# Reordering the TensorE and VectorE steps of the first head pair in a fused attention and channel-mix kernel

**Profiler page.** The page is one execution under the profiler, slowest core; times in us unless marked ns, Lnnn a source line. Parts: engine busy times, 40 slices in busy tenths (PEclk is TensorE's granted clock), DMA queues, the critical chain, the costliest instruction groups (busy, mean ns, idle before and its releaser), DMA issues.

```text
span 775.4 us, 17077 instructions
## 1 busy us (share of the span) xinstructions
PE 763.2 (98%) x6317; PEld 638.6 (82%) x6317; DVE 641.8 (83%) x998; ACT 449.9 (58%) x1049; POOL 453.9 (59%) x357
## 2 busy tenths in 40 slices
PE   7999999999999999999999999999999999999998
PEld 5777777887777887777779999999999999999997
DVE  7887988888989988989997888988778888766655
ACT  4676678777778777778844446452455444333431
POOL 3799999999999999999995113321223421231100
PEclk9999999999999999999999999999999999999999
DMA  8676766676766686724412453124365121512212
GB/s 186 148 174 143 156 156 139 148 173 144 156 154 139 149 177 143 174 50 128 100 55 82 126 134 109 55 95 137 77 166 139 55 68 55 177 55 69 68 28 82
DMA packets 119122, 92.47 MB, mean 119 GB/s; under 512 B 78400, under 2 KB 100736, under 8 KB 115456
## 3 DMA queue, kind: packets, MB, share of 16 engines
q1 hardware_dynamic: 118880, 91.32, 47.9%
q10 hardware_dynamic: 160, 0.07, 0.0%
HBM read 78.09 MB, written 13.27 MB: 118 GB/s over the span
## 4 chain that ended last, share of the span: by engine, by line
PE 90%; DVE 3%; POOL 3%; ACT 2%; issue 1%; DMA 1%; SPq 0%; POOLq 0%; ACTq 0%; DVEq 0%
PE banks L1463 25%; PE banks L1452 21%; PE banks L846 16%; PE banks L835 14%; PE banks L779 5%; PE banks L833 4%; POOL acc L677 2%; DVE pm L1181 2%; PE banks L1430 1%; PE banks L866 1%; PE banks L787 1%; POOL acc L686 1%; DMA k_in_rows<-in_k_dram 1%; PE banks L812 0%; ACT xg_a L349 0%
## 5 line engine op out<-in xcount | busy, mean ns | idle before, releaser
L677 POOL TENSOR_TENSOR acc<-acc,pT 128x576 f32<-128x576 f32 x160 | 238.5, 1490 | 23.5 <-POOL acc L677 0.4
L1463 PE MATMUL banks<-w2f,hT 128*128 128x512 f32 x858 | 211.0, 391 | 0.0
L1039 ACT ACTIVATE pT<-banks 128x576 f32<-128x576 f32 x288 | 172.2, 660 | 37.1 <-PE banks L833 30.3
L1463 PEld LDWEIGHTS banks<-w2f,hT 128*128 128x128 f32 x858 | 159.9, 188 | 27.6
L1181 DVE TENSOR_REDUCE pm<-banks 128x2 f32<-128x1024 f32 x128 | 153.4, 1222 | 33.5 <-PE banks L779 31.3
L835 PE MATMUL banks<-qT,kT 64*128 64x288 f32 x1728 | 162.8, 298 | 3.4 <-ACT zs L927 1.6
L1541 ACT ACTIVATE hT<-mid 128x384 fp32r<-128x384 f32 x88 | 46.3, 526 | 180.6 <-DVE mid L1608 180.1
L835 PEld LDWEIGHTS banks<-qT,kT 64*128 64x128 f32 x1728 | 133.6, 184 | 18.5 <-DVE pm L1181 6.4
L846 PE MATMUL banks<-pT,vn 128*64 128x288 f32 x1152 | 146.0, 408 | 0.0
L454 POOL TENSOR_TENSOR w_sums<-w_stage 128x256 f32<-128x256 f32 x22 | 17.9, 816 | 215.6 <-DMA w_stage<-in_moe_w_ch_dram 215.5
L1608 DVE TENSOR_TENSOR mid<-banks,mid 128x384 f32<-128x384 f32 x154 | 85.6, 556 | 55.6 <-PE banks L1452 51.0
(11 more groups left out here) (134 smaller groups left out, 923.1 us busy)
## 6 DMA issues: line engine op xcount, KB each, us to landing
q_in_rows<-in_q_dram SPq DMA_DIRECT2D x56, 284.0 KB, 5.2
k_in_rows<-in_k_dram SPq DMA_DIRECT2D x56, 284.0 KB, 5.3
w_stage<-in_moe_w_ch_dram SPq DMA_DIRECT2D x24, 512.0 KB, 4.1
w_stage<-in_moe_w_ch_dram SPq DMA_DIRECT2D x48, 256.0 KB, 2.7
vn<-in_v_dram SPq DMA_DIRECT2D x16, 576.0 KB, 4.6
tokens<-xn SPq DMA_DIRECT2D x18, 256.0 KB, 2.7
token_sums<-tokens SPq DMA_DIRECT2D x72, 64.0 KB, 2.8
out_dram<-x SPq DMA_DIRECT2D x15, 256.0 KB, 3.1
```

What stands on the lines that cost most here:

```text
L677: nc.gpsimd.tensor_tensor(total, pT[:, h % 2, 0] if kt == 1 else total, pT[:, h % 2, kt], ALU.add).then_inc(chained, 1)
L1039: nc.scalar.activation(pT[:, h % 2, kt], pair_banks("S", n)[:, :, 0:HW], ACT.Exp, scale=SCALE).then_inc(exp_done, 1)
L1463: last = nc.tensor.matmul(banks[:, k % 2 * (CT // 2) + kk], hT[:, k, a, tokens], w2f[:, (2 * u + k // 2) % 4, b], start=p == 0 and k < 2 a ...
```

**Starting point.**

| what | before |
|---|---|
| median of 3 runs | 777.26 us (776.95 to 778.31) |
| the profiled execution: its own time, its span | 777.1 us, 775.4 us |
| TensorE busy (matmuls) | 763.2 us, 98% |
| VectorE busy | 641.8 us, 83% |
| GpSimd busy | 453.9 us, 59% |
| ScalarE busy | 449.9 us, 58% |
| granted TensorE clock | 1.0 |
| GpSimd's busy tenths, slices 3 to 20 of 40 (39 to 388 us) | 9 in every slice |

**Reference program.**

```python
q_pool = q.reshape(B, H, S // 2, 2, D).mean(axis=3)
scores = scale * np.matmul(q_pool, k.transpose(0, 1, 3, 2))
scores = scores - np.max(scores, axis=-1, keepdims=True)
attn = np.exp(scores)
attn = attn / (np.sum(attn, axis=-1, keepdims=True) + 1e-09)
x = np.matmul(attn, v)            # heads side by side: 4 x 576 x 512
xn = (x - mu) / np.sqrt(var + 1e-06) * g_ln
out = x + np.maximum(xn @ w_ch1, 0.0) @ w_ch2      # 512 -> 2048 -> 512
```

**Patch.** Three strings differ. `PAIR_0` keeps its steps, in another order and partly in other banks: the first `E` goes ahead of the first `M`, the second `E` ahead of `SH`, some `M` stand one score tile earlier or later, a score tile comes behind the last `M`, and at the end the second `SH` (now bank 4) stands ahead of the second `PV`, with `KA` behind both. In `VECTOR_0` `Q` goes ahead of `c`, both additions of `a` stand together behind `K`, and `p` stands behind `q`.

```diff
-    PAIR_0 = ("M@2 E@1 S@6 S@0 M@4 S@2 S@6 M@0 S@4 M@2 SH@7 E@6 S@4 S@0 M@6 L@4 M@2 S@0 S@6 S@2 M@0 S@6 S@4 M@2 S@6 "
-              "M@0 S@4 S@6 S@2 M@0 S@4 S@6 M@2 PV@0 KQ@1 KA@6 SH@5 PV@3")
+    PAIR_0 = ("E@3 M@2 S@0 S@6 M@4 S@2 M@0 S@6 S@4 M@2 E@6 SH@7 S@0 S@4 M@6 M@2 S@0 L@4 S@6 M@0 S@2 S@6 S@4 "
+              "M@2 S@6 M@0 S@4 S@2 S@6 M@0 S@4 M@2 S@6 PV@0 KQ@1 SH@4 PV@3 KA@6")
...
-    VECTOR_0 = "l e m m c m e m m m l m m m m m c a Q K p a q k"
+    VECTOR_0 = "l e m m c m e m m m l m m m m m Q c K a a q p k"
```

**Estimate beforehand.** GpSimd's chain of additions, without slack behind the first pair, was taken to set the attention's end. 777.26 + 1.2 - 0.4 = 778.0 us, taken as 777.8 because exponentials come a little sooner; range 776.0 to 779.2 us.

**Outcome.** Run time went up by 0.57%.

The changed kernel takes 781.23 us (median of 6 runs, 781.06 to 784.03), the kernel before 777.24 us (median of 6). The ratio is 1.0057, with a 95% interval of 1.0046 to 1.0068: 4.0 us slower, outside the predicted range.

A forecast was written before the change was run, and what follows sets the result against it.

The forecast's parts named there:

- TensorE's better order in the first pair: Between 17 and 44 us: 0.7 us less for TensorE up to the values' product, a gain not reaching the end.
- The gain on VectorE: First pair: VectorE's maxima end about 0.9 us sooner, so GpSimd resumes some 1.2 us later.
- 2.1 us of turned queries and keys: First pair: turned queries and keys (0.75 and 1.22 us) and a short piece of keys go ahead of VectorE's sum.
- The slack that was none: GpSimd's 0.43 us wait for an exponential at 357.82 us: that much of its delay should vanish there.
- the term of 0.4 us: Subtracted from GpSimd's 1.2 us delay for its later 0.43 us wait at 357.82 us.
- that the delay is carried as it is: From the first pair to the attention's end: GpSimd's 1.2 us delay, less 0.4, is added to 777.26 us.
- its way to a slower end: Maxima gain nothing, additions collide more: 2.1 us less 0.4, plus a few tenths, about 779.2 us; slower by over 0.2%: 0.17.

**Why the prediction was wrong.**

**What bounds the kernel.** The prediction held that TensorE's better order in the first pair does not reach the end, because GpSimd's additions run almost without a pause behind it and set the end of the attention. That was right. With VectorE's order put back, TensorE's new order and banks alone took 776.90 us beside 777.50 us, no change that the noise lets be told. With two of GpSimd's additions in one pair cut to a column, and nothing else, the changed kernel took 778.44 us beside 777.50, 0.9 us above the kernel before instead of 4.0.

**The main cause.** The change puts VectorE's sum of two exponential tiles behind the turned queries and keys. GpSimd waits for that sum, started again 1.64 us later (39.06 against 37.42 us), and had no slack to take it back. On its way to the end the delay grew, because VectorE's sums and GpSimd's additions stretch each other: GpSimd's last addition of the attention started 4.14 us later (403.85 against 399.71 us), and the kernel is 4.0 us slower. The new VectorE order alone, on the kernel before, took 782.04 us at full clock and 783.49 us in the median.

**The gain on VectorE.** The prediction let the maxima end 0.9 us sooner, put 2.1 us of turned queries and keys ahead of the sum, and so had GpSimd resume 1.2 us later. The last reduction ended 0.57 us sooner (35.49 against 36.06 us), and what stood newly ahead of the sum took 2.22 us; the sum started 1.65 us later (38.16 instead of 36.51 us). TensorE reached the product with the values 0.18 us sooner, not 0.7, and the first row sums 0.53 us sooner.

**The slack that was none.** The prediction took 0.43 us off, because GpSimd paused so long in the fifteenth pair and the exponential was named as the cause. In the changed kernel GpSimd comes there almost 4 us later and still pauses 0.43 us, with another releaser named. In all eight kernels traced the pause stands at this place of GpSimd's stream with 0.43 us, from 5.9 us earlier than before to 4.8 us later; a wait for another engine would have changed with the shift. So nothing of the delay could vanish in it, and the term of 0.4 us was worth 0.

**The step that failed: that the delay is carried as it is.** The prediction took 1.2 - 0.4 = 0.8 us to the end, and its way to a slower end stopped at 779.2 us. The measured delay was 1.64 us at the start, 2.03 us after the first addition, which took 1.79 instead of 1.41 us since VectorE's second addition ran beside it, 2.0 to 2.3 us from the second to the fourth pair, 3.48 us in the twelfth and 4.14 us at the end. In the middle pairs it grows by 0.16 us a pair: GpSimd's period is 23.37 us in the eighth pair instead of 23.19, with one addition at 1.94 instead of 1.41 us, where VectorE's sum runs beside it. With that VectorE sum cut to one column in pairs 3 to 14, no addition of GpSimd was stretched in the eighth pair, its period was 22.51 us, and the kernel took 774.84 us, 2.2 us less than the kernel before beside it (777.05 us), although GpSimd began about as late in the first pair. The growth depends on the lag: with GpSimd made early again by the two cut additions, it stood still at 0.5 us; with the sum only one step later on the kernel before it stood at 1.6 to 1.7 us from the fourth pair to the twelfth. The prediction did name collisions between the two engines in its way to a slower end, but gave them a few tenths of a us for all pairs; the delay grew by 2.5 us from GpSimd's restart to its last addition (from 1.64 to 4.14).

The Trainium skill, "SBUF — State Buffer", section "Who interferes with whom", states that a VectorE instruction with two SBUF inputs contends with a GpSimd instruction that reads SBUF, and that the one that comes second waits for the whole of the other. The traces agree: VectorE's sum took 0.76 us with GpSimd standing still and 1.60 us beside its additions, and with two elements a partition it still took 1.31 us. VectorE's subtraction with one input in PSUM, which also runs beside GpSimd's additions, took 0.74 to 0.76 us in every trace; no trace has it with GpSimd standing still throughout. By that rule a shift of one engine against the other alters what each pair loses.

**TensorE late in the attention.** In the changed kernel GpSimd's period of 23.37 us is longer than the 23.27 us between TensorE's row sums in the kernel before. So TensorE's lead of 0.5 us is used up, and it falls in behind GpSimd: its product with the values came at 243.58, 266.92 and 290.28 us, 23.34 and 23.36 us apart, and its row sums at 322.68 us against 322.73. In the fifteenth pair TensorE waited 1.38 us for VectorE's maxima, which stood behind a sum that had waited for GpSimd.

**What stays open.** In the middle pairs a lag of 2.2 us or more grew in the three kernels that had it there, and one of 1.7 us or less stood still in three others; what decides between them is open. So is which of GpSimd's additions meets which of VectorE's in the last four pairs, where another 0.7 us is lost. With two of GpSimd's additions cut the profiled execution stayed 1.85 us above that of the kernel before, of which GpSimd's last addition explains 0.7; the rest arises in the channel mix, and why is open.

**What to carry to other kernels.**

An engine with a busy share of 59% over the whole span can be the one that sets the end: look at it stage by stage, and ask whether it has any idle time behind the place of the change. A step that feeds such an engine goes ahead of those that feed engines with slack, even where VectorE gains nothing by it. And where two engines stretch each other's instructions, a delay is not carried as a constant: read the period of both over the repeated part, since a few tenths per turn are soon more than the delay itself.

**What the runs showed of the hardware.**

**VectorE and GpSimd stretch each other.** In the middle pairs a 128x576 fp32 addition on GpSimd takes 1.41 us where VectorE's sum does not run and up to 1.94 us beside VectorE's sum of two SBUF tiles, which goes from 0.76 to 1.60 us. In the last four pairs single ones take 2.15 us on GpSimd and 1.99 us on VectorE. Cut to two elements a partition VectorE's sum still took a mean of 0.94 us. The groups of VectorE between 100 and 300 us, changed kernel and then the one with the sum cut in pairs 3 to 14:

```profile
L1126 DVE TENSOR_TENSOR acc_end<-pT 128x576 f32<-128x576 f32 x18 | 26.6, 1477 | 0.0
```

```profile
L1127 DVE TENSOR_TENSOR acc_end<-pT 128x2 f32<-128x2 f32 x18 | 17.0, 943 | 0.0
```

**GpSimd pauses 0.43 us now and then.** Before, it did so at 162.08 (0.44 us) and 357.82 us, in the changed kernel at 164.79 and 361.82 us, each time at about the same place of its stream, as in the six other kernels traced (0.43 or 0.44 us). The cause is open; what the profile names as releaser changes from kernel to kernel.

**Behind a wait of 3 us TensorE's clock fell in some executions and not in others.** Windows of the changed kernel, PE to POOL busy in us, then the granted clock, the share of the DMA engines and GB/s:

```profile
404.00:406.00 2.00, 0.54 (x16) 0.57 (x20) 1.60 (x2) 0.58 (x2) 2.00 (x2) 0.92 0.00 0
406.00:408.00 2.00, 2.00 (x23) 1.92 (x16) 0.57 (x2) 0.80 (x3) 1.86 (x2) 0.50 0.03 8
408.00:410.00 2.00, 2.00 (x10) 2.00 (x10) 1.82 (x5) 0.00 (x0) 2.00 (x3) 0.72 0.00 0
```

Between 406 and 408 us the granted clock is 0.50, the lower level of 1.2 GHz, after TensorE had stood idle for 3.01 us; the row sums took 1.02 instead of 0.70 us. The same windows of the kernel with VectorE's new order alone, behind an idle time of 3.02 us:

```profile
404.00:406.00 2.00, 0.00 (x0) 0.00 (x0) 2.00 (x2) 0.00 (x0) 1.92 (x2) 1.00 0.00 0
406.00:408.00 2.00, 1.78 (x31) 1.48 (x32) 0.98 (x3) 1.27 (x3) 2.00 (x2) 1.00 0.03 8
408.00:410.00 2.00, 2.00 (x12) 2.00 (x12) 1.82 (x5) 0.00 (x0) 1.86 (x3) 1.00 0.00 0
```

There the clock stayed at 1.00. The changed kernel took 781.06 to 781.37 us in four executions at a mean clock of 1.000, and 782.64 and 784.03 us at 0.998 and 0.996. That the wait is the cause is not shown: with VectorE's two additions apart, three of four executions were at 0.998 as well, and the trace of the fourth, at full clock, has no wait of 3 us there but two shorter ones, 1.17 and 1.47 us.
